# Pooled attention with a channel mix: another order of score tiles, maxima and additions in pairs 1 to 12

## The edit

Pairs 1 to 12 get a step string of their own for TensorE and ScalarE (`PAIR_MIDDLE`: 18 `S`, 9 `M` as before, in other places and banks) and one for VectorE (`VECTOR_MIDDLE`: the first addition `a` behind the 7th maximum; the end tile's maximum after that of the rest; `k` ahead of `q`). `LATE` shrinks from pairs 2 to 13 to pair 13, so in pairs 2 to 12 GpSimd closes the first half right behind its chain.

```diff
+    MIDDLE = range(1, PAIRS-3)
+    PAIR_MIDDLE = ("M@6 S@4 M@0 S@2 M@4 S@6 S@2 S@0 M@6 M@4 S@2 S@0 S@6 S@2 M@0 S@4 S@6 S@2 M@4 S@0 S@6 S@2 S@0 M@4 "
+                   "S@6 S@2 M@0 E@6 L@4 PV@3 KA@6 KQ@4 SH@0 PV@2 Z@3")
...
     VECTOR_LATE = "P m m m m m m m m m e l c Q K p a q k a"
-    LATE = range(2, PAIRS - 2)
+    VECTOR_MIDDLE = "P m m m m m m m a m m l e c Q K p k q a"
+    LATE = (PAIRS - 3,)
...
-        for kind, bank in parsed(PAIR_0 if j == 0 else PAIR_STEPS if j + 1 < PAIRS else PAIR_END):
+        for kind, bank in parsed(PAIR_0 if j == 0 else PAIR_MIDDLE if j in MIDDLE else PAIR_STEPS if j + 1 < PAIRS else PAIR_END):
...
-                for op in (VECTOR_0 if j == 0 else VECTOR_LATE if j in LATE else VECTOR_STEPS).split():
+                for op in (VECTOR_0 if j == 0 else VECTOR_MIDDLE if j in MIDDLE else VECTOR_LATE if j in LATE else VECTOR_STEPS).split():
```

## The computation

```python
# q, k, v: (4, 8, 1152, 64) float32
q_pool = q.reshape(B, H, S // 2, 2, D).mean(axis=3)
scores = scale * np.matmul(q_pool, k.transpose(0, 1, 3, 2))
scores = scores - np.max(scores, axis=-1, keepdims=True)
attn = np.exp(scores)
attn = attn / (np.sum(attn, axis=-1, keepdims=True) + 1e-09)
x = np.matmul(attn, v)                   # -> (4, 576, 512) with heads side by side
xn = (x - mean(x)) / np.sqrt(var(x) + 1e-06) * g_ln
out = x + np.maximum(xn @ w_ch1, 0.0) @ w_ch2
```

## The kernel as it stood

| | |
|---|---|
| median of the runs | 778.13 us |
| the profiled execution | 777.1 us, span 775.4 us |
| busy over the span: TensorE / VectorE / ScalarE / GpSimd | 98% / 83% / 58% / 59% |
| granted TensorE clock | 1.0 of full speed |
| chain that ended last: TensorE / VectorE / GpSimd / ScalarE | 90% / 3% / 3% / 2% |
| 180 to 220 us: busy TensorE / VectorE / ScalarE / GpSimd | 39.95 / 35.62 / 30.21 / 37.71 us of 40 |
| pair 5 to pair 6, start of the first `PV` on TensorE (L846) | 150.84 and 174.10 us |
| last `add_rest` on GpSimd (L686) | starts 399.71 us, takes 1.46 us |

### Profiler output for the unedited kernel

How to read it: one execution, slowest core, us unless ns; L and a number is a source line. 1 busy time by engine, 2 the same in 40 slices (tenths; PEclk the granted TensorE clock), 3 DMA queues, 4 the chain that set the end, 5 groups by cost and what they waited for, 6 DMA issues and landing times.

```text
span 775.4 us, 17077 instructions
## 1 busy us (share of the span) xinstructions
PE 763.2 (98%) x6317; PEld 638.6 (82%) x6317; DVE 641.8 (83%) x998; ACT 449.9 (58%) x1049; POOL 453.9 (59%) x357
## 2 busy tenths in 40 slices
PE   7999999999999999999999999999999999999998
PEld 5777777887777887777779999999999999999997
DVE  7887988888989988989997888988778888766655
ACT  4676678777778777778844446452455444333431
POOL 3799999999999999999995113321223421231100
PEclk9999999999999999999999999999999999999999
DMA  8676766676766686724412453124365121512212
GB/s 186 148 174 143 156 156 139 148 173 144 156 154 139 149 177 143 174 50 128 100 55 82 126 134 109 55 95 137 77 166 139 55 68 55 177 55 69 68 28 82
DMA packets 119122, 92.47 MB, mean 119 GB/s; under 512 B 78400, under 2 KB 100736, under 8 KB 115456
## 3 DMA queue, kind: packets, MB, share of 16 engines
q1 hardware_dynamic: 118880, 91.32, 47.9%
q10 hardware_dynamic: 160, 0.07, 0.0%
HBM read 78.09 MB, written 13.27 MB: 118 GB/s over the span
## 4 chain that ended last, share of the span: by engine, by line
PE 90%; DVE 3%; POOL 3%; ACT 2%; issue 1%; DMA 1%; SPq 0%; POOLq 0%; ACTq 0%; DVEq 0%
PE banks L1463 25%; PE banks L1452 21%; PE banks L846 16%; PE banks L835 14%; PE banks L779 5%; PE banks L833 4%; POOL acc L677 2%; DVE pm L1181 2%; PE banks L1430 1%; PE banks L866 1%; PE banks L787 1%; POOL acc L686 1%; DMA k_in_rows<-in_k_dram 1%; PE banks L812 0%; ACT xg_a L349 0%
## 5 line engine op out<-in xcount | busy, mean ns | idle before, releaser
L677 POOL TENSOR_TENSOR acc<-acc,pT 128x576 f32<-128x576 f32 x160 | 238.5, 1490 | 23.5 <-POOL acc L677 0.4
L1463 PE MATMUL banks<-w2f,hT 128*128 128x512 f32 x858 | 211.0, 391 | 0.0
L1039 ACT ACTIVATE pT<-banks 128x576 f32<-128x576 f32 x288 | 172.2, 660 | 37.1 <-PE banks L833 30.3
L1463 PEld LDWEIGHTS banks<-w2f,hT 128*128 128x128 f32 x858 | 159.9, 188 | 27.6
L1181 DVE TENSOR_REDUCE pm<-banks 128x2 f32<-128x1024 f32 x128 | 153.4, 1222 | 33.5 <-PE banks L779 31.3
L835 PE MATMUL banks<-qT,kT 64*128 64x288 f32 x1728 | 162.8, 298 | 3.4 <-ACT zs L927 1.6
L1541 ACT ACTIVATE hT<-mid 128x384 fp32r<-128x384 f32 x88 | 46.3, 526 | 180.6 <-DVE mid L1608 180.1
L835 PEld LDWEIGHTS banks<-qT,kT 64*128 64x128 f32 x1728 | 133.6, 184 | 18.5 <-DVE pm L1181 6.4
L846 PE MATMUL banks<-pT,vn 128*64 128x288 f32 x1152 | 146.0, 408 | 0.0
L454 POOL TENSOR_TENSOR w_sums<-w_stage 128x256 f32<-128x256 f32 x22 | 17.9, 816 | 215.6 <-DMA w_stage<-in_moe_w_ch_dram 215.5
L1608 DVE TENSOR_TENSOR mid<-banks,mid 128x384 f32<-128x384 f32 x154 | 85.6, 556 | 55.6 <-PE banks L1452 51.0
(11 more groups left out here) (134 smaller groups left out, 923.1 us busy)
## 6 DMA issues: line engine op xcount, KB each, us to landing
q_in_rows<-in_q_dram SPq DMA_DIRECT2D x56, 284.0 KB, 5.2
k_in_rows<-in_k_dram SPq DMA_DIRECT2D x56, 284.0 KB, 5.3
w_stage<-in_moe_w_ch_dram SPq DMA_DIRECT2D x24, 512.0 KB, 4.1
w_stage<-in_moe_w_ch_dram SPq DMA_DIRECT2D x48, 256.0 KB, 2.7
vn<-in_v_dram SPq DMA_DIRECT2D x16, 576.0 KB, 4.6
tokens<-xn SPq DMA_DIRECT2D x18, 256.0 KB, 2.7
token_sums<-tokens SPq DMA_DIRECT2D x72, 64.0 KB, 2.8
out_dram<-x SPq DMA_DIRECT2D x15, 256.0 KB, 3.1
```

The source lines that it names most:

```text
L677: nc.gpsimd.tensor_tensor(total, pT[:, h % 2, 0] if kt == 1 else total, pT[:, h % 2, kt], ALU.add).then_inc(chained, 1)
L1039: nc.scalar.activation(pT[:, h % 2, kt], pair_banks("S", n)[:, :, 0:HW], ACT.Exp, scale=SCALE).then_inc(exp_done, 1)
L1463: last = nc.tensor.matmul(banks[:, k % 2 * (CT // 2) + kk], hT[:, k, a, tokens], w2f[:, (2 * u + k // 2) % 4, b], start=p == 0 and k < 2 a ...
```

## On the chip

The kernel needs nearly the same time, 0.45% more.

The changed kernel took 780.77 us (median of five runs, 780.38 to 781.93) against 777.45 us for the kernel before on the same chip: a ratio of 1.0045 with a 95% interval of 1.0034 to 1.0056, about 3.3 us slower. The profiled execution has a span of 778.9 us against 775.4 us.

The account below looks back on a forecast made before the run. GpSimd, running additions back to back until 399.71 us, was taken to set the end of the attention. 778.1 us plus 2.4 us for later closing additions, with TensorE's gain hidden, gave about 780.5; predicted 780.4 us, range 777.8 to 782.3.

Parts of the forecast that it names:

- starting point: Whole kernel: the time before the change, taken as 778.1 us, to which 2.4 us was added.
- The cost of a closing addition: GpSimd, pairs 2 to 12: waiting for its own chain costs some 0.12 us at two places per pair, 2.4 us in all.
- GpSimd sets the end: End of attention: TensorE waits 1.5 us for GpSimd before the last row sums; moving GpSimd's last addition moves the kernel equally.
- the buffer of exponentials: Exponentials wait for GpSimd to leave their buffer, so TensorE can't run far ahead; no size given.
- TensorE's gain is hidden: TensorE, period 23.26 us: new tile order may remove some bank stalls, but waits for GpSimd hide the gain.
- The way to a faster kernel: Rival: moving VectorE's additions off the second chain ends their GpSimd collision, 0.31 us twice per pair, about 773.7 us; faster: 0.13.

## Afterwards

### Why the prediction was right

**The main cause.** GpSimd sums the exponentials of each half of a pair in a chain of additions and ends it with a closing addition. After the change it closes the first half of pairs 2 to 12 right behind its own chain, which lengthens its period from about 23.2 to 23.4 us in eleven pairs, and GpSimd is what the attention waits for. In the changed kernel with only these closing additions put back behind the chain of the second half, the span of the profiled execution fell from 778.9 to 776.1 us, beside 775.4 us for the kernel before: 2.8 of 3.5 us. GpSimd's last addition started at 399.71 us before the change, at 403.21 us after, and at 400.44 us with the closing put back.

**How near the time came.** 780.4 us was forecast and 780.77 us measured, but part of this is luck. The forecast added 2.4 us to 778.1 us. Measured beside the changed kernel the kernel before took 777.45 us, and the change cost 3.3 us. A starting point 0.7 us too high made up for most of a step 0.9 us too small. The direction and the cause are not luck.

**The cost of a closing addition.** The forecast took 23.40 against 23.18 us from two neighbouring pairs of the kernel before, one of either kind, and read the difference as a wait of the addition for the chain's last result. That held. In the changed kernel a closing addition, which reads the chain's result, starts 0.08 us after the chain's end, and the operation behind it, which doesn't need the closing addition's result, starts 0.04 us before the end of that. The size was a little small. These are GpSimd's query sums (one a pair) of pairs 1 and 11, first in the kernel before, then in the changed one:

```profile
73.22 1.44 POOL L648 TENSOR_TENSOR q_sums<-q_in_rows 128x576 f32<-128x576 f32 x1
305.37 1.44 POOL L648 TENSOR_TENSOR q_sums<-q_in_rows 128x576 f32<-128x576 f32 x1
...
73.23 1.44 POOL L652 TENSOR_TENSOR q_sums<-q_in_rows 128x576 f32<-128x576 f32 x1
308.01 1.44 POOL L652 TENSOR_TENSOR q_sums<-q_in_rows 128x576 f32<-128x576 f32 x1
```

Between them GpSimd took 234.78 us instead of 232.15, so 0.26 us a pair and not 0.22, which makes 2.9 instead of 2.4 us for eleven pairs. The delay was 2.6 us at the query sum of pair 11, 3.2 us at that of pair 12 and 3.5 us at the last addition; the 0.6 us above 2.9 came in pair 12 and behind it, and no run was made for them. The GPSIMD Engine Reference of the Trainium skill, section "Instruction dispatch", says that completion gates only what waits on the instruction's semaphore and does not hold back the next instruction, which a core starts as soon as it has finished its own share. The trace agrees: only the independent addition starts early.

**GpSimd sets the end.** Right. TensorE waited 1.5 us for GpSimd at the last row sums in both kernels, with GpSimd 3.5 us later in the second. Leaving one addition of GpSimd out of each of eleven pairs made the changed kernel 6.1 us faster and the kernel before only 1.9 us, little more than its wait of 1.5 us. The one run that looks different has a second cause in it: the early closing alone, in the old order of tiles, took 781.35 us with GpSimd's last addition 2.95 us later, but there VectorE, with its addition already behind the 5th maximum, held TensorE up as well, and TensorE no longer waited for GpSimd at the last row sums.

**A second place that was not forecast in detail.** The forecast named the buffer of exponentials, which ScalarE may overwrite only when GpSimd has read it, as what keeps TensorE from running ahead. It became a real stall, in one pair. The chain of pair 12's second half ended at 328.14 us before and at 332.58 us after: some 3 us of accumulated delay, and 1.4 us because the closing addition now stands ahead of the second chain instead of behind it. In the kernel before, the exponential that overwrites the buffer started at 330.60 us, with 2.5 us to spare; after the change it waited 2.4 us and TensorE 2.0 us. The chain and the exponential in the kernel before:

```profile
319.80 8.34 POOL L677 TENSOR_TENSOR acc<-acc,pT 128x576 f32<-128x576 f32 x5
...
330.60 3.52 ACT L1039 ACTIVATE pT<-banks 128x576 f32<-128x576 f32 x6 [0.17 <-PE banks L833]
```

That pushed TensorE back, but there is no sign that it added to the end: between this stall and its last addition GpSimd waited for nothing longer than 0.43 us, as in the kernel before, and GpSimd decided the end.

**TensorE's gain is hidden.** The forecast put a gain of TensorE from the new order of tiles at nothing, because GpSimd would hide it. The sum came out right by this, but there was hardly a gain to hide. In most pairs TensorE's row sums follow each other by about 23.17 us (182.51 to 205.68) instead of 23.27 us, but in four of ten they took 23.30 to 23.48 us. The first and the last of these eleven row sums, in the kernel before and in the changed one:

```profile
66.74 0.70 PE L866 MATMUL banks<-acc,tile_ones 128*32 128x128 f32 x24
299.46 0.70 PE L866 MATMUL banks<-acc,tile_ones 128*32 128x128 f32 x24
...
66.29 0.70 PE L870 MATMUL banks<-acc,tile_ones 128*32 128x128 f32 x24
298.84 0.70 PE L870 MATMUL banks<-acc,tile_ones 128*32 128x128 f32 x24
```

That is 232.72 us before and 232.55 us after, and TensorE waited nowhere for GpSimd in these pairs. With eleven of GpSimd's additions left out of both kernels it is 232.69 and 232.47 us, so GpSimd is not what took the gain away; the kernels then took 775.79 us in the old order and 774.70 us in the new. With the closing additions put back in the changed kernel it is 232.04 us. What slows the four pairs was not tested.

**The way to a faster kernel that did not come.** The forecast's rival was that spreading VectorE's additions over both chains ends their collision with GpSimd. It only moved: a chain took 7.67 us where no addition of VectorE fell on it and 8.32 us where two did, and now takes 7.99 and 8.02 us with one on each, a sum of 16.01 instead of 15.99 us.

**What stays open.** In the changed kernel with the closing additions put back, 0.7 us of span remains over the kernel before, and the comparison of times shows about 1 us (ratio 1.0014, 1.0005 to 1.0022). In the trace GpSimd began pair 1 0.2 us later and needed 25.75 instead of 25.49 us from the query sum of pair 11 to that of pair 12, where one addition took 2.04 instead of 1.42 us. Why, and where the last 0.2 us went, was not tested. Six of that kernel's eleven runs had a mean granted clock of 0.998 or less, and only one of eighteen of the kernel before; the cause of this is open too.

### What to carry to other kernels

Where an in-order engine has no idle time at all, the order of its operations still has a price: put an operation that doesn't need the last result between a chain and whatever consumes that chain. Here 0.12 to 0.13 us at each of 22 places became almost 3 us. And before improving the engine that looks busiest, find which engine's last operation the next stage waits for; while GpSimd was the later of the two here, a better order for TensorE was worth nothing.

### What the runs showed of the hardware

VectorE's addition of two SBUF tensors and GpSimd's chain slow each other. GpSimd loses 0.32 to 0.35 us for each addition (7.67, 7.99 and 8.32 us for five operations with none, one and two of them), on the first chain as on the second. VectorE's addition took 0.76 us at 36.51 us in the kernel before, while GpSimd stood idle, and 1.52 us as the median of its 32. The GPSIMD Engine Reference of the Trainium skill, section "Key points", says that the two engines share their SBUF interfaces and contend when a VectorE instruction has two SBUF inputs; the trace agrees.

A stall of TensorE may cost more than its length. In the kernel before with the early closing alone, in the old order of tiles, TensorE stood still for 1.80 us up to 267 us, at full clock until then, and the next row sums came 26.56 us after the last instead of 23.4 us. Windows of that run (busy time by engine, granted clock, DMA share, GB/s):

```profile
266.00:268.00 2.00, 1.01 (x10) 1.00 (x12) 2.00 (x2) 0.10 (x1) 1.86 (x2) 0.89 0.98 214
268.00:270.00 2.00, 2.00 (x20) 1.92 (x18) 1.29 (x2) 1.20 (x2) 1.86 (x2) 0.50 0.83 156
270.00:272.00 2.00, 2.00 (x14) 1.45 (x16) 1.69 (x2) 0.65 (x1) 1.78 (x3) 0.76 0.03 8
272.00:274.00 2.00, 2.00 (x18) 1.15 (x16) 1.83 (x8) 1.54 (x7) 2.00 (x2) 1.00 0.00 0
```

The granted clock fell to 0.50 of full speed, the lower of the two levels (1.2 instead of 2.4 GHz), and was back at 1.00 from 272 us. In the changed kernel's profiled execution a stall of 2.0 us in pair 13 left the clock at 1.00, so such a stall does not always do it.
